# First block mixed by three engines, a four-bank first layer while the pipeline fills, and the second layer's input weights loaded ahead

## What was changed

In the head, VectorE mixes two token rows of four. GpSimd only multiplies the seven taps of the other two rows, alternating between two buffers; ScalarE doubles the tail columns of each product, and TensorE sums the taps by matmuls against the identity into the banks in which the turned block is wanted. The transposes that kept TensorE busy there go. In the fill, the first 20 chunks go round four banks (h2 is the fourth), and TensorE waits for the chunk four back and not three back. The DMA queue issues the loads of w_in2 ahead of the store of the mixing weights of blocks 1 and 2, and the first half of w_out2 ahead of the next x load. The tables that say at which chunk ScalarE and GpSimd round and split weights are set anew, and the filler matmuls (BUSY) stand at chunks 3 and 19 instead of 2 and 3.

```diff
--- before.py
+++ after.py
@@ -241,6 +241,8 @@
 
         const_step = sem("const_step")
         rows_mixed_pool = sem("rows_mixed_pool")
+        rows_doubled = sem("rows_doubled")
+        row_taps = sem("row_taps")
         in_lo = [sem("in1_lo"), sem("in2_lo")]
         tail_w_lo = [sem("in1_tail_lo"), sem("in2_tail_lo")]
         out_lo = [sem("out1_lo"), sem("out2_lo")]
@@ -274,8 +276,12 @@
             return 0 <= n < NB
 
 
+        FOUR_BANKS = NC + 4
+        h1_four = [*h1, h2]
+
         def h1_bank(s, c):
-            return h1[((s + 1) * NC + c) % 3]
+            n = (s + 1) * NC + c
+            return h1_four[n % 4] if n < FOUR_BANKS else h1[(n - FOUR_BANKS) % 3]
 
         def h2_bank(s, c):
             j = s * NC + c - SHIFT
@@ -321,21 +327,20 @@
         X2_TAIL_LO = 6
 
 
-        IN_HI = {13: ((1, 0),), 14: ((1, 1),), 15: ((1, 2), (1, 3),)}
-        TAIL_HI = {9: ((1, 0),), 10: ((1, 1),), 13: ((1, 2),), 16: ((1, 3),)}
-        OUT_HI = {1: ((0, 0),), 3: ((0, 1),), 5: ((0, 2),), 7: ((0, 3),), 17: ((1, 0), (1, 1)), 20: ((1, 2), (1, 3),)}
-        OUT_LO = {2: ((0, 0),), 3: ((0, 1),), 8: ((0, 2),), 9: ((0, 3),), 17: ((1, 0),), 18: ((1, 1),), 21: ((1, 2),), 22: ((1, 3),)}
-        EXP_1, SUM_1, RECIP_1, SCALE_1 = 0, 0, 2, 4
-
-        IN1_HI = {0: (2,), 2: (3,)}
+        IN_HI = {10: ((1, 0),), 11: ((1, 1),), 16: ((1, 2),), 17: ((1, 3),)}
+        TAIL_HI = {8: ((1, 0),), 9: ((1, 1),), 12: ((1, 2),), 13: ((1, 3),)}
+        OUT_HI = {4: ((0, 0),), 5: ((0, 1),), 6: ((0, 2),), 7: ((0, 3),), 14: ((1, 0),), 15: ((1, 1),), 20: ((1, 2),), 21: ((1, 3),)}
+        OUT_LO = {8: ((0, 0), (0, 1),), 9: ((0, 2),), 11: ((0, 3),), 15: ((1, 0),), 16: ((1, 1),), 21: ((1, 2),), 22: ((1, 3),)}
+        EXP_1, SUM_1, RECIP_1, SCALE_1 = 1, 1, 3, 4
+
+        IN1_HI = {2: (2,), 3: (3,)}
         IN1_LO = {2: (2,), 3: (3,)}
-        IN_LO = {14: ((1, 0),), 15: ((1, 1),), 16: ((1, 2), (1, 3),)}
-        TAIL_LO = {11: ((1, 0),), 12: ((1, 1),), 14: ((1, 2),), 16: ((1, 3),)}
-
-
-
-        BUSY_HEAD = (0, 0, 3, 3, 3, 3, 3, 3, 3, 3, 3, 3, 3)
-        BUSY = {2: 12, 3: 4}
+        IN_LO = {12: ((1, 0), (1, 1),), 17: ((1, 2),), 18: ((1, 3),)}
+        TAIL_LO = {12: ((1, 0), (1, 1),), 13: ((1, 2),), 14: ((1, 3),)}
+
+
+
+        BUSY = {3: 20, 19: 14}
 
 
         EARLY_NUM = 1
@@ -401,6 +406,9 @@
 
         ROW_STEPS = 2 * K
 
+        ROWS = TPP // 2
+        row_products = [mixed[:, ROWS:TPP, :], mix_sum[:, 0:ROWS * 2 * P].rearrange("p (t d) -> p t d", d=2 * P)]
+
         @block.sync
         def _(sp):
             def load_x(blk):
@@ -454,13 +462,13 @@
             sp.wait_ge(gen_stored[0], 16)
             load_mix_w(1, slice(0, A_TAPS), mix_w_a)
             sp.dma_start(w_slot(out_slot[1]), w_half(w_out1, 1)).then_inc(out1_staged[1], 16)
+            load_tail(1, w_in2, slice(0, F), in2_tail_staged)
+            sp.wait_ge(in_lo[0], 4)
+            sp.dma_start(in_slot, w_in2[0:P, :]).then_inc(in2_staged, 16)
             sp.wait_ge(gen_scaled, 2)
             store_gen(1)
             sp.wait_ge(gen_stored[1], 16)
             load_mix_w(1, slice(A_TAPS, K), mix_w_b)
-            load_tail(1, w_in2, slice(0, F), in2_tail_staged)
-            sp.wait_ge(in_lo[0], 4)
-            sp.dma_start(in_slot, w_in2[0:P, :]).then_inc(in2_staged, 16)
 
             def mix_done(blk, taps):
 
@@ -512,13 +520,13 @@
                     else:
                         sp.wait_ge(y_tail_ready, 1)
                         sp.dma_start(y[P:D, bass.ds(count(BLOCK, s - 1, 0), BLOCK)], y_tail[D2:P, :]).then_inc(y_stored, 16)
+                if s == -1:
+                    stage_out2(0)
                 if is_block(s + 3):
                     mix_done(s + 2, K)
                     load_x(s + 3)
                 if is_block(s + 2):
                     copy_tail(s + 2)
-                if s == -1:
-                    stage_out2(0)
                 if is_block(s + 3):
                     load_mix_w(s + 3, slice(A_TAPS, K), mix_w_b)
                 if s == -1:
@@ -569,26 +577,20 @@
 
 
             def row_product(k):
-                w = w_rows.rearrange("p (t h k) -> p t h k", h=H, k=K)[:, TPP - 1, :, k:k + 1].to_broadcast([P, H, G])
-                out = mixed[:, TPP - 1, 0:D] if k == 0 else mix_rows[:, 0:D]
-                nc.gpsimd.tensor_tensor(out.rearrange("p (h g) -> p h g", g=G),
-                                        x_rows[:, TPP - 1 + k, :].rearrange("p (h g) -> p h g", g=G), w,
+                w = w_rows.rearrange("p (t h k) -> p t h k", h=H, k=K)[:, ROWS:TPP, :, k:k + 1] \
+                    .to_broadcast([P, ROWS, H, G])
+                nc.gpsimd.tensor_tensor(row_products[k % 2][:, :, 0:D].rearrange("p t (h g) -> p t h g", g=G),
+                                        x_rows[:, ROWS + k:TPP + k, :].rearrange("p t (h g) -> p t h g", g=G), w,
                                         ALU.mult).then_inc(rows_mixed_pool, 1)
 
             pool.wait_ge(rows_step, 6)
             pool.wait_ge(x_rows_loaded[0], 16)
-            row_product(0)
-            row = mixed[:, TPP - 1, :]
-            for k in range(1, K):
-                if k == 1:
+            for k in range(K):
+                if k == 2:
                     pool.wait_ge(x_rows_loaded[1], 16)
-                else:
-                    pool.wait_ge(rows_mixed_pool, 2 * k - 1)
+                if k > 1:
+                    pool.wait_ge(row_taps, k - 1)
                 row_product(k)
-                pool.wait_ge(rows_mixed_pool, 2 * k)
-                nc.gpsimd.tensor_tensor(row[:, 0:D], row[:, 0:D], mix_rows[:, 0:D], ALU.add).then_inc(rows_mixed_pool, 1)
-            pool.wait_ge(rows_mixed_pool, 2 * K - 1)
-            nc.gpsimd.tensor_copy(row[:, D:2 * P], row[:, P:D]).then_inc(rows_mixed_pool, 1)
 
             def split_in(m, i):
                 cols = fourth(F, i)
@@ -767,16 +769,24 @@
 
 
             pe.wait_ge(const_step, 2)
-            for step, times in enumerate(BUSY_HEAD):
-                pe.wait_ge(rows_mixed, step + 1)
-                for _ in range(times):
-                    pe.transpose(h2[:, 0:P], ident, ident)
-            pe.wait_ge(rows_mixed_pool, 2 * K)
-            for part, out in enumerate((h2, h1[2])):
-                pe.wait_ge(rows_mixed, ROW_STEPS - 1 + part)
-                for t in range(TPP):
-                    last = pe.transpose(out[:, t * P:(t + 1) * P], mixed[:, t, part * P:(part + 1) * P], ident)
-                last.then_inc(x1_turned, 1)
+            def row_sums(k, part, out):
+                for t in range(ROWS):
+                    last = pe.matmul(out[:, (ROWS + t) * P:(ROWS + t + 1) * P],
+                                     row_products[k % 2][:, t, part * P:(part + 1) * P], ident,
+                                     start=k == 0 and t == 0, stop=k == K - 1 and t == ROWS - 1)
+                return last
+
+            for k in range(K):
+                pe.wait_ge(rows_doubled, k + 1)
+                for part, out in enumerate((h2, h1[2])):
+                    last = row_sums(k, part, out)
+                    if k == K - 1:
+                        pe.wait_ge(rows_mixed, ROW_STEPS - 1 + part)
+                        for t in range(ROWS):
+                            last = pe.transpose(out[:, t * P:(t + 1) * P], mixed[:, t, part * P:(part + 1) * P], ident)
+                        last.then_inc(x1_turned, 1)
+                if k < K - 1:
+                    last.then_inc(row_taps, 1)
 
 
             def first_of_all():
@@ -807,9 +817,12 @@
                         if s == -1 and c % 4 == 0:
                             pe.wait_ge(in_lo[0], c // 4 + 1)
                             pe.wait_ge(tail_w_lo[0], c // 4 + 1)
-                        if has1(s, c, 3):
-
-                            pe.wait_ge(g1_ready, count(NC, s + 1, c - 2))
+                        n = (s + 1) * NC + c
+                        if n >= FOUR_BANKS:
+
+                            pe.wait_ge(g1_ready, n - 2)
+                        elif n >= 4:
+                            pe.wait_ge(g1_ready, n - 3)
                         first_product(h1_bank(s, c), (w_in_hi[0], w_in_lo[0], w_in_tail[0]), x1[(s + 1) % 2],
                                       c).then_inc(h1_ready, 1)
 
@@ -863,6 +876,8 @@
                         if out is h2:
                             if has2(s, c, IN2_LAG + 1):
                                 pe.wait_ge(g2_ready, count(NC, s, n))
+                            else:
+                                pe.wait_ge(g1_ready, FOUR_BANKS)
                         elif p < 3:
                             pe.wait_ge(g1_ready, CHUNKS)
                         else:
@@ -895,7 +910,7 @@
 
                 def keep_busy(times):
                     for _ in range(times):
-                        pe.matmul(h2, w_in_hi[0][:, 0:P], x1[0][0][:, :], start=True, stop=True)
+                        pe.matmul(acc2[0], w_in_hi[0][:, 0:P], x1[0][0][:, :], start=True, stop=True)
 
                 for c in range(NC):
```

(14 more changed lines are left out.)

## What the kernel has to compute

```python
def _attn_ref(x, weight_gen):            # x: 2 x 4096 x 192, weight_gen: 2 x 4096 x 8 x 7
    w = np.exp(weight_gen - np.max(weight_gen, axis=-1, keepdims=True))
    w = w / (np.sum(w, axis=-1, keepdims=True) + 1e-09)
    x_pad = concatenate([zeros((B, 6, D)), x], axis=1)
    x_unf = x_pad[:, idx, :].reshape(B, S, 7, 8, 24)      # a causal window of 7 tokens
    return np.einsum('bshk,bskhg->bshg', w, x_unf).reshape(B, S, D)

def _moe_ref(x, w_in, w_out, a, b):      # 8192 tokens, 192 -> 2048 -> 192
    h = x @ w_in
    P = a[0] + a[1] * h + a[2] * h**2 + a[3] * h**3
    Q = 1.0 + np.abs(b[0]) * np.abs(h) + np.abs(b[1]) * h**2
    return (P / (Q + 1e-06)) @ w_out

def _moe2_ref(x, w_in, w_out):
    h = x @ w_in
    return (h * np.clip(h + 3.0, 0.0, 6.0) / 6.0) @ w_out

def reference(...):
    return _moe2_ref(_moe_ref(_attn_ref(x, weight_gen).reshape(8192, 192), ...), ...)
```

## The kernel as it stood

| what | us |
|---|---|
| median of 3 runs | 1237.43 (1237.05 to 1237.47) |
| the profiled execution | 1236.94 |
| its span | 1235.1 |
| PE busy in the span | 1198.0 (97%) |
| DVE, ACT, POOL busy | 1165.6, 1161.3, 1122.6 |
| PE busy from 0 to 10, from 10 to 20 | 1.41, 8.96 |
| PE, DVE, ACT busy in 15.9 to 93.2 (77.30) | 62.70, 71.51, 64.88 |
| PE, DVE, ACT busy in 93.2 to 111.4 (18.20) | 10.75, 16.90, 16.35 |
| PE, DVE, ACT busy in 111.4 to 140 (28.60) | 27.96, 28.14, 27.22 |
| longest waits of the DMA queue (SP) for the scaled weights of block 1 and 2 | 9.2 |

### One profiled run, no edit

The page is one execution under the profiler, slowest core; times in us unless marked ns, Lnnn a source line. Parts: engine busy times, 40 slices in busy tenths (PEclk is TensorE's granted clock), DMA queues, the critical chain, the costliest instruction groups (busy, mean ns, idle before and its releaser), DMA issues.

```text
span 1235.1 us, 19138 instructions
## 1 busy us (share of the span) xinstructions
PE 1198.0 (97%) x5161; PEld 963.0 (78%) x5161; DVE 1165.6 (94%) x1876; ACT 1161.3 (94%) x2180; POOL 1122.6 (91%) x883
## 2 busy tenths in 40 slices
PE   5887999999999999999999999999999999999998
PEld 4335888888888888888888888888888888888876
DVE  7999999999999999999999999999999999999933
ACT  5788999999999999999999999999999999999954
POOL 7979999999999999999999999999999999966664
PEclk9998999999999999999999999999999999999999
DMA  7853231233223133322412332132333222010000
GB/s 198 184 112 88 67 78 36 57 71 85 60 65 75 36 73 76 71 61 49 98 41 61 74 81 68 46 78 50 68 73 73 61 53 43 14 22 23 5 22 18
DMA packets 64693, 80.65 MB, mean 65 GB/s; under 512 B 15816, under 2 KB 42184, under 8 KB 64328
## 3 DMA queue, kind: packets, MB, share of 16 engines
q1 hardware_dynamic: 63384, 77.46, 26.8%
q0 software_dynamic: 1200, 1.97, 1.4%
HBM read 57.49 MB, written 9.98 MB: 55 GB/s over the span
## 4 chain that ended last, share of the span: by engine, by line
PE 89%; DVE 4%; ACT 3%; issue 2%; POOL 1%; DMA 0%; DVEq 0%; SPq 0%; ACTq 0%; POOLq 0%
PE h L749 9%; PE h L753 9%; PE h L750 9%; PE h L752 9%; PE h L751 9%; PE acc L756 9%; PE acc L766 9%; PE acc L763 9%; PE acc L757 9%; PE acc L760 9%; DVE early L1248 1%; DVE q_recip L1256 1%; DVE early L1275 1%; ACT early L991 1%; DVE early L1242 1%
## 5 line engine op out<-in xcount | busy, mean ns | idle before, releaser
L677 POOL TENSOR_TENSOR g_lo<-late,g_hi 128x512 fp32r<-128x512 f32 x255 | 344.1, 1350 | 58.1 <-ACT g_hi L1028 37.9
L667 POOL TENSOR_TENSOR g_lo<-early,g_hi 128x512 fp32r<-128x512 f32 x240 | 324.9, 1354 | 0.0
L749 PE MATMUL h<-x_hi,w_in_hi 128*128 128x512 f32 x511 | 203.3, 398 | 23.3 <-DVE early L1275 22.4
L1283 DVE SCALAR_TENSOR_TENSOR late<-late,h 128x512 f32<-128x512 f32 x256 | 174.3, 681 | 42.7 <-ACT late L1016 41.3
L750 PE MATMUL h<-x_lo,w_in_hi 128*128 128x512 f32 x511 | 199.7, 391 | 0.0
L753 PE MATMUL h<-x_tail_lo,w_in_tail 128*128 128x512 f32 x511 | 199.6, 391 | 0.0
L752 PE MATMUL h<-x_tail_hi,w_in_tail 128*128 128x512 f32 x511 | 199.5, 390 | 0.0
L751 PE MATMUL h<-x_hi,w_in_lo 128*128 128x512 f32 x511 | 199.5, 390 | 0.0
L1236 DVE SCALAR_TENSOR_TENSOR early<-early,coef,h 128x512 f32<-128x512 f32 x256 | 189.4, 740 | 4.4 <-ACT early L977 3.3
L756 PE MATMUL acc<-g_hi,w_out 128*128 128x512 f32 x496 | 193.3, 390 | 0.1
L757 PE MATMUL acc<-g_hi,w_out 128*128 128x512 f32 x496 | 193.2, 390 | 0.0
(11 more groups left out here) (113 smaller groups left out, 2417.2 us busy)
## 6 DMA issues: line engine op xcount, KB each, us to landing
mix_w<-mix_weights SPq DMA_DIRECT2D x75, 192.0 KB
mix_w<-mix_weights SPq DMA_DIRECT2D x75, 144.0 KB
x_win<-in_x SPq DMA_DIRECT2D x15, 393.0 KB, 3.2
mix_w<-mix_weights SPq DMA_DIRECT2D x60, 96.0 KB
mix_w<-mix_weights SPq DMA_DIRECT2D x60, 72.0 KB
out_y<-late SPq DMA_DIRECT2D x16, 256.0 KB, 2.1
late<-late SPq DMA_DIRECT2D x31, 128.0 KB, 2.2
x_tail_hi<-tail_hi SPq DMA_DIRECT2D x60, 64.0 KB, 2.0
```

Source lines behind the costliest of these rows:

```text
L667: nc.gpsimd.tensor_tensor(g1_lo[p][:, :], neg_g[p], g1_hi[p][:, :].bitcast(F32), ALU.subtract).then_inc(g1_lo_ready, 1)
L677: nc.gpsimd.tensor_tensor(g2_lo[p][:, :], gate[p], g2_hi[p][:, :].bitcast(F32), ALU.subtract).then_inc(g2_lo_ready, 1)
L749: pe.matmul(out[:, :], w_hi[:, cols], hi[:, :], start=True, stop=False)
```

## A guess before measuring

VectorE was taken to pace the fill, and TensorE the stretch from 111.4 us on. Gains of 0.7 + 1.3 + 1.5 + 1.0 = 4.5 us, less a little for fillers and chain latencies, gave 1233.2 us, range 1230.2 to 1236.4.

## Measured

Run time stayed within half a per cent, up by 0.38%.

The kernel after takes 1242.06 us (median of 6 runs, 1240.74 to 1242.88), the kernel before 1237.45 us beside it (6 runs). The ratio is 1.0038, with a 95% interval of 1.0028 to 1.0048: 4.6 us slower, outside the predicted range and on the other side of no change.

What follows compares the result with a forecast made beforehand.

Steps and rivals of the forecast that it cites:

- One step of the prediction: TensorE is busy 27.96 of 28.60 us from 111.4 us on, so the end moves only with when this stretch begins.
- Loading w_in2 ahead uses a 9.2 us wait of the DMA queue and should cost nothing: DMA queue in the fill: w_in2 loads issued earlier fit a 9.2 us wait of the queue, at no cost.
- The strongest way to the other side: w_in2's 2 MB delay block 1's last three taps; GpSimd, ScalarE, VectorE stall some 5 us: 1239 us; slower given 0.06.
- Head, 0.7 us of gain: Head: VectorE's smaller operations end nearly 3 us sooner, but the other rows' taps end near 15 us; 0.7 us gained.
- Start of the fill, 1.3 us: Start of fill: two weight casts and an exponential leave ScalarE's path ahead of chunk 0 for chunks 1 to 3; 1.3 us.
- Fourth bank, 1.5 us: Fill: chunk 3 made early, with twenty fillers behind it, closes VectorE's largest gap, 1.60 us at 37.88; 1.5 us gained.
- Casts spread out, 1.0 us: Fill: paired casts delayed ScalarE, then VectorE, by 0.4 to 0.8 us in two places; spreading them gives about 1 us.

## Afterwards

### Why the prediction was wrong

The prediction was 1233.2 us, 4 us faster, and the kernel took 1242.06, 4.6 us slower. The main cause is the place of the w_in2 loads, which were taken to cost nothing: they hold up the store of the mixing weights, and VectorE stands 8.73 us for what comes behind it. The second cause is the new head, which was taken for a gain and is a loss. Four kernels differ in these two things alone (the kernel before took 1237.45 us beside the kernel after and 1237.36 beside the other three):

| us | w_in2 ahead of the store | w_in2 behind it, as before |
|---|---|---|
| new head | 1242.06 (the kernel after) | 1237.02 |
| old head | 1237.77 | 1234.84 |

The loads cost 5.0 us beside the new head and 2.9 beside the old; the head costs 4.3 us with the loads ahead and 2.2 with them behind. Together they cost 7.2 us, and the rest of the change, 2.5 us faster than the kernel before, does not pay for them. Some 2.1 us belong to neither alone: a head that ends later also has the store issued later (37.02 us for 35.17), behind the same loads, and VectorE's gap is 8.73 us where it is 6.62 with the old head. By these times the loads are 0.7 us ahead of the head, which the intervals of some 1.2 us do not separate; the traces put the loads first, with 8.73 us of gap against a start of the fill that is 1.55 us later than before.

One step of the prediction, that from about 111 us on the end moves only with the moment at which the fill ends, was right. This is the last point of the fill at which TensorE waits for VectorE, before and after:

```profile
120.54 0.50 PE L749 MATMUL h<-x_hi,w_in_hi 128*128 128x512 f32 x1 [0.64 <-DVE early L1275]
...
126.58 0.50 PE L751 MATMUL h<-x_hi,w_in_hi 128*128 128x512 f32 x1 [0.21 <-DVE early L1300]
```

From there to the end of the span it is 1114.0 to 1115.0 us in all eight traces, so the differences arise ahead of it. In the kernel after, TensorE waits for VectorE 0.6 us in all from 130 us to the end.

- **"Loading w_in2 ahead uses a 9.2 us wait of the DMA queue and should cost nothing": wrong, and the step that turned the sign.** It took a queue that waited to issue for DMA engines that were idle. They were full from 30 to 34 us before the change. The 2 MB were issued from 30.3 to 34.9 us, the store at 37.02, and it landed 15.89 us later (2.4 before), 0.5 us behind the last of the 2 MB. The queue then waited 15.5 us for it before it could issue the loads that read what it stored. GpSimd stood 6.40 us for these taps, ScalarE 8.92 us for the mixed block, VectorE 8.73 us for ScalarE. In the kernel before, this move alone gave 1238.19 us, a ratio of 1.0008 whose interval just reaches 1: GpSimd waited 7.9 us, but VectorE only 2.56, for GpSimd had idle time behind the mixing.
- **The strongest way to the other side: the right mechanism, with too small a chance and size.** It named this stall, at 5 us, and 1239 us. The chance of 0.06 for a slower kernel followed from the step above. The 5.0 us understate what the place of the loads and the tables cost together: with the loads put back, the new tables let ScalarE ask for w_in2's tail before it landed, and VectorE still lost 3.63 us. With these two casts at chunks 10 and 11 as well, the kernel took 1234.06 us, 8.0 us under the kernel after.
- **Head, 0.7 us of gain: wrong sign.** The prediction had GpSimd's products of two token rows at about 1.0 us and a tap at about 1.3 us through two buffers, with the sums done near 15 us. The products took 0.86 us (the first 1.23), and 1.2 to 1.3 us a tap is what the traces show once TensorE runs at full pace; the sums were done at about 18.5 us. Left out was TensorE's speed at the start. The records of the first three taps took 2.05, 1.92 and 1.95 us for eight, the fourth tap's 1.08: half the pace, that of 1.2 and not of 2.4 GHz. TensorE was idle until 7.77 us. The granted clock is given as 1.00 throughout this stretch (7 to 19 us), so that column does not show it; the durations do. The Trainium skill, "TensorE: Matmul & The Clock Gate", Part 1, says that the default state is throttled and activity releases the throttle; the durations agree. At half pace GpSimd waited for its buffers (2.04 and 0.77 us). VectorE was done with its two rows at 12.92 us, 3.1 us sooner than before (15.98), as forecast, and from 13.38 us it stood 5.30 us. With the loads put back, the first matmul of chunk 0 came at 18.80 us with the new head and at 16.85 with the old one: 1.95 us late, 2.2 us in the time.

  By the full pace alone (six steps of about 1.25 us from 7.9 us, and 1.6 us from the last tap's start to chunk 0) I estimate 17 us, as with the old head, so even then there is no gain; this was not run. With 24 filler transposes from 1.51 to 6.06 us chunk 0 came at 18.06 us: TensorE gained its full pace in them, stood idle for 1.97 us, and the granted clock was 0.50 from about 8.5 to 11.9 us. So how much TensorE's slow start costs is not shown by a run.
- **Start of the fill, 1.3 us (weight casts and an exponential moved from ahead of chunk 0's reciprocal to chunks 1 to 3): right.** From VectorE's first operation of the fill to chunk 0's g it took 7.07 us before (20.40 to 27.47) and 5.44 after (21.95 to 27.39): 1.6 us less.
- **Fourth bank, 1.5 us: right in the trace.** VectorE's gap of 1.60 us at 37.88 us is gone: from 21.95 us to the large gap VectorE has none. What the bank gives without the new tables, the moved fillers and the earlier load of half of w_out2 was not run apart.
- **Casts spread out, 1.0 us: hidden.** In the kernel after, VectorE's small gaps in the later fill sum to 1.57 us (0.20, 0.33, 0.67, 0.37) against 2.08 before (0.47, 0.37, 0.80, 0.44). With the old head and the old place of the loads only 0.38 us of them was left, but a gap of 2.04 us behind w_in2's tail took its place, which the new tables opened. So the rest of the change was worth 2.5 us and not the 3.8 of these three terms.

Executions of one of these kernels differ by up to 5 us (1232.98 to 1238.08), and each ratio here has an interval of some 1.2 us to either side, so a difference of under 1 us between two of them is taken for no difference.

### What to carry to other kernels

A DMA queue that waits to issue is not a free DMA: look at the share of the DMA engines in that stretch, and at what small transfer with a dependent comes next, since a store of 0.22 MB behind 2.8 MB took 15.9 us and not 2.4. Two causes in a row are not priced by putting one back: the loads cost 5.0 us beside the new head and 2.9 beside the old. When a load is moved, the places at which its data are first used must be set with it, for an engine that works in order turns one early use into a stop of everything behind it. Work that is moved to TensorE at the very start of a kernel was done at half pace here, and fillers that ended 2 us ahead of it did not change that.

### What the runs showed of the hardware

- A small store waits behind bulk loads issued before it on the same queue: 2.4 to 4.7 us from issue to landing with w_in2 issued after it, 12.6 to 15.9 us with the 2 MB of w_in2 and 0.77 MB of w_out1 ahead. The Trainium skill, "DMA: Bandwidth & Descriptors", section "Queues, rings and completion order", says that on each DMA engine descriptors are consumed in ring order; the trace agrees: the store landed 0.5 us after the last of w_in2.
- TensorE at the start ran at half pace for 5.3 us of work although the granted clock read 1.00: eight records took 1.92 to 2.05 us up to 13 us, and 1.08 then. 24 transposes from 1.51 to 6.06 us raised the pace, but after 1.97 us of idle time the granted clock read 0.50 from about 8.5 to 11.9 us, and the tap in this stretch took 1.92 us again.
- GpSimd's product of 384 elements took 1.23 us the first time and 0.86 then; that of 192 took 0.79 on average for the first two and 0.52 to 0.53 then.
